# Order of the engines' work in the expert stage of an attention and mixture-of-experts kernel

**Profile.** The page is one execution under the profiler, slowest core; times in us unless marked ns, Lnnn a source line. Parts: engine busy times, 40 slices in busy tenths (PEclk is TensorE's granted clock), DMA queues, the critical chain, the costliest instruction groups (busy, mean ns, idle before and its releaser), DMA issues.

```text
span 711.2 us, 16483 instructions
## 1 busy us (share of the span) xinstructions
PE 676.8 (95%) x5070; PEld 580.4 (82%) x5071; DVE 497.9 (70%) x804; ACT 350.4 (49%) x783; POOL 239.2 (34%) x490
## 2 busy tenths in 40 slices
PE   7798989999999999999999889999999999899985
PEld 6677889898999989989987677888888888688863
DVE  5777798888888888887736638546677757595342
ACT  3554656656656656655424435224463636262220
POOL 3112434554411211211302434544444444353451
PEclk9899999999999999999999999999999999999997
DMA  9906997788676676642254779856979897835430
GB/s 317 326 25 141 224 249 183 198 213 211 161 196 147 159 196 149 151 135 66 66 181 120 216 212 247 220 109 172 275 183 285 211 259 215 227 101 117 107 84 32
DMA packets 69366, 125.97 MB, mean 177 GB/s; under 512 B 10574, under 2 KB 43598, under 8 KB 69200
## 3 DMA queue, kind: packets, MB, share of 16 engines
q1 hardware_dynamic: 43872, 84.62, 43.8%
q0 software_dynamic: 9616, 24.33, 11.4%
q10 hardware_dynamic: 15840, 16.52, 10.8%
HBM read 74.05 MB, written 14.09 MB: 124 GB/s over the span
## 4 chain that ended last, share of the span: by engine, by line
PE 78%; DVE 6%; DMA 5%; issue 4%; ACT 3%; ACTq 2%; POOL 1%; SPq 1%; DVEq 0%; POOLq 0%
PE banks L1427 70%; PE banks L1463 3%; DMA x_quads<-xs 2%; PE banks L1445 2%; ACT prob L721 1%; ACTq L832 1%; DMA q_sb<-q_t 1%; DVE hmax L1052 1%; DMA xs<-x_rows,rows_now 1%; DVE banks L1040 1%; DVE uT_lo L1035 1%; PE banks L1578 1%; DMA u_quads<-u_sb 1%; DMA prob_quads<-prob 0%; ACT rT_hi L843 0%
## 5 line engine op out<-in xcount | busy, mean ns | idle before, releaser
L1427 PE MATMUL banks<-slots_hi_lo,rT_hi 128*128 128x512 f32 x464 | 144.9, 394 | 2.5 <-DVE rT_lo L1239 2.4
L1427 PE MATMUL banks<-slots_hi_lo,xsT_hi 128*128 128x512 f32 x464 | 127.3, 397 | 7.6 <-issue 4.9
L1427 PEld LDWEIGHTS banks<-slots_hi_lo,xsT_hi 128*128 128x128 f32 x464 | 88.0, 191 | 28.3 <-issue 10.2
L1427 PEld LDWEIGHTS banks<-slots_hi_lo,rT_hi 128*128 128x128 f32 x464 | 87.5, 190 | 21.7 <-issue 3.2
L1427 PE MATMUL banks<-slots_hi_lo,rT_lo 128*128 128x512 f32 x232 | 91.0, 392 | 0.0
L1427 PE MATMUL banks<-wout_hi,uT_hi 128*128 128x264 f32 x384 | 81.4, 293 | 2.5 <-DVE probT L1031 1.3
L643 POOL DMA_DIRECT2D x_quads<-xs x112 | 63.5, 572 | 48.0 <-DMA xs<-x_rows,rows_now 38.1
L1427 PE MATMUL banks<-wout_hi,uT_lo 128*128 128x264 f32 x384 | 78.0, 285 | 0.0
L1427 PE MATMUL banks<-wout_lo,uT_hi 128*128 128x264 f32 x384 | 78.0, 285 | 0.0
L1427 PE MATMUL banks<-slots_hi_lo,xsT_lo 128*128 128x512 f32 x232 | 72.7, 395 | 0.0
L1239 DVE TENSOR_TENSOR rT_lo<-banks,rT_hi 128x1024 fp32r<-128x1024 f32 x29 | 35.5, 1225 | 49.0 <-ACT rT_hi L843 46.8
(11 more groups left out here) (183 smaller groups left out, 1236.5 us busy)
## 6 DMA issues: line engine op xcount, KB each, us to landing
raw_w<-experts SPq DMA_DIRECT2D x56, 512.0 KB, 5.3
r_quads<-r_sb ACTq DMA_DIRECT2D x104, 128.0 KB
u_quads<-u_sb SPq DMA_DIRECT2D x88, 128.0 KB, 3.4
v_sb<-v_win SPq DMA_DIRECT2D x24, 384.0 KB, 4.9
k_sb<-k_win SPq DMA_DIRECT2D x22, 384.0 KB, 3.8
prob_quads<-prob SPq DMA_DIRECT2D x63, 128.0 KB, 3.8
x_quads<-xs POOLq DMA_DIRECT2D x112, 64.0 KB
x_rows<-x SPq DMA_DIRECT2D x24, 264.0 KB, 2.1
```

Source lines behind the costliest of these rows:

```text
L1427: ins = mm(o, lhs, rhs(part, k, n), start=(k == first and lhs is not None and part == 0 and parts == (0, 1)), stop=(k == final and parts = ...
```

**Starting point.**

| what | us |
|---|---|
| time before, median of 3 runs (lowest to highest) | 707.28 (706.56 to 708.86) |
| span of the profiled execution | 711.2 |
| TensorE busy in it | 676.8 (95%) |
| VectorE busy | 497.9 (70%) |
| ScalarE busy | 350.4 (49%) |
| 450 to 500 us: TensorE busy, products started | 50.00, 223 (0.224 each) |
| first layer of the tile from 410.08 to the next product group | 6.97 (to 417.05) |
| first layer of the tile from 608.96 to the next product group | 6.95 (to 615.91) |
| second layer of the last tile but one, 689.39 to 696.83 | 7.44 |
| four issues of relu's transfers by ScalarE, from 603.70 | 2.56 |

**Task.**

```python
logits = x @ w_gate                       # 3072 x 8
e_idx = np.argmax(logits, axis=1)
# probs: softmax of the logits
gate_w = probs[np.arange(N), e_idx]
eom = 1.0 / (1.0 + np.exp(-(x @ w_output_gate)))
for e in range(E):                        # 8 experts
    mask = e_idx == e
    h = np.maximum(x[mask] @ w1[e], 0.0)  # 512 -> 1024
    ye = h @ w2[e]                        # 1024 -> 512
    out[mask] = gate_w[mask, None] * eom[mask, e, None] * ye
```

**Change tried.** Five things, all in the expert stage. VectorE does the turn of relu's rows first in a step, and the weight pieces ahead of `turn_x` of the tile after the next. The w2 pieces of expert 1 are made half in step 2 and half in step 3, where they were all in step 2. ScalarE makes relu's high part and the gate's exponentials ahead of the issues of relu's transfers. Live tiles are tested in pairs, with a second test inside the first. And TensorE takes four of the eight chunks of tile 2's second layer in step 3 and four in step 4, where it took five and three.

```diff
--- before.py
+++ after.py
@@ -407,8 +407,9 @@
             for t in range(begin, 6):
                 step(At(0, t))
             with eng.Fori(3, NTILE // 2) as n:
-                live(At(n, 0))
-                live(At(n, 1))
+                with eng.If(last >= (At(n, 0) + -LEAST).i):
+                    step(At(n, 0))
+                    live(At(n, 1))
             if final:
                 with eng.If(last % 2 == 0):
                     final(At(last // 2 + LEAST // 2, 0))
@@ -929,11 +930,11 @@
                 xt(t + 1)
                 if by_pe(t):
                     high_r(t)
-                else:
+                elif not by_pe(t + -1):
+                    high_r(t + -1)
+                gate_exp(t + 1)
+                if not by_pe(t):
                     quads_r(t)
-                gate_exp(t + 1)
-                if not by_pe(t) and not by_pe(t + -1):
-                    high_r(t + -1)
                 if isinstance(t.i, int) and t.i == 2:
                     pieces(1, 1)
                 split_next(act, pieces, t, found)
@@ -1364,10 +1365,10 @@
             gate_value(At(0, 0))
             gate_value(At(0, 1))
 
-            def pieces(part, e_next):
+            def pieces(part, e_next, which=range(W1C // CH)):
 
                 def emit(slot):
-                    for c in range(W1C // CH):
+                    for c in which:
                         hi = part * W1C + c * CH
                         dve.wait_ge(w_hi[part][c], e_next)
                         nc.vector.tensor_tensor(slot[:, EW + hi:EW + hi + CH], raw[part][:, c * CH:(c + 1) * CH],
@@ -1389,21 +1390,25 @@
 
             def step_c(t):
                 found = next_experts(dve, t)
+                if not by_pe(t) and not by_pe(t + -1):
+                    turn_r(t + -1)
                 xt(t + 1)
                 gate_max(t + 1)
                 if by_pe(t):
                     low_r(t)
                     result(t + -1)
                     gate_value(t + 1)
-                elif not by_pe(t + -1):
-                    turn_r(t + -1)
+                    pieces(1, 1, range(0, 2))
+                    turn_x(t + 2)
+                    return
+                if by_pe(t + -1):
+                    pieces(1, 1, range(2, W1C // CH))
+                else:
                     low_r(t + -1)
                     result(t + -2)
                     gate_value(t)
+                split_next(dve, pieces, t, found)
                 turn_x(t + 2)
-                if isinstance(t.i, int) and t.i == 2:
-                    pieces(1, 1)
-                split_next(dve, pieces, t, found)
 
             def ending(t):
                 turn_r(t)
@@ -1705,9 +1710,9 @@
             def step_c(t):
                 hidden(t, range(KD))
                 if by_pe(t + -1):
-                    expert_out(t + -1, range(0, 5))
+                    expert_out(t + -1, range(0, 4))
                 elif by_pe(t + -2):
-                    expert_out(t + -2, range(5, KF))
+                    expert_out(t + -2, range(4, KF))
                 else:
                     expert_out(t + -2)
```

**Forecast.** TensorE was taken to set the pace in the expert stage, so only its idle and slow products could be won. The terms 2.8 + 4.0 + 2.0 - 1.3 = 7.5 us gave 699.8 us, range 697.0 to 705.0.

**Effect.** The edit cost 1.2% of the run time.

The changed kernel takes 718.86 us (715.52 to 720.58, 6 runs), the kernel before 708.27 us (706.56 to 710.17, 6 runs). The ratio is 1.0122, with a 95% interval from 1.0096 to 1.0147: slower by about 1.2%.

A forecast was written before the change was run, and what follows sets the result against it.

The forecast's parts named there:

- This should cost about 1.3 us in all.: Expert stage: relu's transfers issued about 1.6 us later, next rows' turn up to 4.6 us later, costing about 1.3 us.
- I count 2.8 us won: Near 404 us: halved pieces remove a 3.59 us idle and slow products; tile 5's rows limit the gain to 2.8 us.
- 2.5 us and 1.5 us of slow products, 4.0 together: Near 604 us: pieces moved into VectorE's wait for rows win 2.5 us idle plus 1.5 us slow products, 4.0 us.
- 2.0 net: Tail: last second layer begins some 2.6 us earlier, less about 0.6 us, a net gain of 2.0 us.
- 0.6 us for one new wait and its slow products: Tail: deduction of about 0.6 us from the 2.6 us gain, for one new wait and its slow products.
- The strongest way to end slower ... 1.5 us each.: Late transfers delay relu and the turn in most of seven weight changes: 10.5 us, giving 709.0 us; chance of slower 0.06.

**Why the prediction was wrong.**

The prediction was 699.8 us, faster by 1.1%; the kernel became slower by 1.2% (718.86 us against 708.27). It saw the waits that the new order takes away, and most of those went; it priced far too low what the new order puts in series on VectorE and ScalarE.

In what follows, rows of a tile are split into a high part (a copy by ScalarE) and a low part (a subtraction by VectorE), and relu's rows likewise; VectorE also turns both; and at a change of expert both engines split the next weights, VectorE in four pieces of 4.6 us together.

**The main cause.** In a step with weight pieces, VectorE must make the low part of the next rows before TensorE can start the next first layer. In the kernel before, the low part came right behind the pieces, 4.5 us after they began; relu's turn (1.25 us) came behind the low part and the turn of x ahead of the pieces. The change puts pieces, turn of x and relu's turn in one line, 6.3 to 7.4 us to the low part. The slack was small: TensorE can start about 1.0 us after the low part begins, and in all steps with pieces of the kernel before but one it started 1.1 to 2.7 us after. The line also starts late. ScalarE's pieces now stand behind relu's high part and the four issues of its transfers, and VectorE waited 20.8 us in 11 times for them. From one turn of relu's rows to the next this ring took 11.79 us in the step followed, and TensorE's two layers take 10.88. VectorE's low part ended nine of TensorE's idles, 13.0 us in all; 7.5 of them are one idle in the early stretch (see below), the rest fell in steps with pieces and in one without.

Runs put a time on the parts, each as a ratio to the kernel before. With relu's turn first as the only change the kernel took 713.98 us against 709.00 (ratio 1.0068, 1.0041 to 1.0096). With ScalarE's new order beside it, 714.45 us (1.0077). With the whole change but the pieces put back behind the turn of x, 713.97 us (1.0079). With the pieces ahead of it too, which is the changed kernel, 718.86 us (1.0122, 1.0096 to 1.0147). So relu's turn ahead of the low part costs some 5 us and the pieces' place 3 to 5 more (the two intervals, 1.0052 to 1.0106 and 1.0096 to 1.0147, touch), 8 to 10 us of a measured 8.6 (by the ratio) to 10.6 us (by the medians).

**"This should cost about 1.3 us in all."** This is the step that failed: the price of issuing relu's transfers 1.6 us later and turning the next rows up to 4.6 us later. It counted late transfers alone and gave nothing to the line of work on VectorE, or to its wait for ScalarE's pieces. Between tile 8 and tile 28 nine steps went over 11.2 us, where two had. Seven are steps with pieces; in the other two the low part stood behind a turn of relu's rows that had waited 1.55 and 2.04 us for late transfers. That relu's transfers come late was right (its idle ended by them rose from 21.5 us in 5 times to 55.8 us in 10, 415 to 680 us). What this costs alone is not clear: with relu's turn first and the issues early the kernel took 711.86 us, with the issues late 714.45 us, and the intervals of the ratios overlap.

**"I count 2.8 us won" near 404 us.** Halving the early pieces was to take away tile 4's wait of 3.59 us, and it went. But TensorE then idled 7.47 us in one piece for tile 5 and ran at a granted clock of 0.50 in the next 5 us. The stretch from tile 3 to tile 7 lost 4.4 us. The prediction named tile 5's rows as the next limit but took from the trace before the time at which they landed, as if it were fixed. Their transfers were issued 3.8 us later, counted from tile 3's first layer, because their gather had not landed. The halved pieces most likely did that themselves: a piece made sooner lets the next weight load start sooner, and that load now goes out 0.8 us ahead of the gather, where it came 3.0 us behind it. But they are not the whole cause: with the early pieces put back whole in the changed kernel the stretch still took 48.7 us. Late issues of relu's transfers are the likely second part. Only the three kernels with neither, whole early pieces and early issues, took 45.5 to 46.3 us for the stretch; three with late issues alone took 48.5 to 49.8, and four with halved pieces 47.5 to 50.3, whichever way they issue.

**"2.5 us and 1.5 us of slow products, 4.0 together" near 604 us.** There a wait of 2.53 us behind the pieces was to go. In the profiled executions the two steps there went from 26.18 to 23.67 us, so 2.5 of the 4.0 came, and were spent in the other steps; TensorE still idled 1.48 us. The slow products of the kernel before had cost 1.7 us: the 24 took 7.17 us, and the 6.95 us of the table ended with the start of the last one. There may be a second error: the kernel before's profiled execution was a long one. In every other run here the time is 1.6 to 1.8 us above the span (719.17 and 717.4 for the changed kernel), so a span of 711.2 us is about 713 us, some 4.6 us over its median; the profile does not explain that the times are shorter than this span. Whether a typical execution has that wait is open. Its two steps were 4.4 us longer than two undisturbed ones, which would fit the excess; but two other kernels idled 2.12 and 2.86 us at the same tile with slow products behind, and one of them was profiled in a typical execution (714.10 us, its median 713.98).

**"2.0 net" in the tail.** The last second layer was to start 2.0 us earlier, and it did, counted from tile 28's first layer, so this part of the mechanism was right. The products behind the new 2.19 us wait took 7.48 us in place of 5.87, which gave 1.6 us back; 0.4 us was left. The term "0.6 us for one new wait and its slow products" was too small.

**"The strongest way to end slower ... 1.5 us each."** The way named was right in part: late relu transfers do set some steps. But it put all of its 10.5 us on them, and its 709.0 us was still 10 us short. Late transfers alone are not it: with their issues put back early in the changed kernel the time rose to 734.85 us, because relu's high part then stood behind the issues, VectorE's low part of relu waited for it (74.4 us in 23 times), and pieces and turn of x waited behind that. The Trainium skill (PSUM — Partial Sum Buffer, "Engine vs sequencer instructions") calls the queues of ScalarE, VectorE and GpSimdE strict FIFO. These runs agree: where both orders around relu's turn were put back (733.68 us), the high part began 1.64 us after its input was ready, behind the issues and the exponentials, and VectorE waited 58.6 us for it in all, against 8.6 us in the changed kernel.

What stays open: what share of the early stretch is due to the late issue of relu's transfers and what to the halved pieces, and how much varies from one execution to the next. Each stretch time is from one profiled execution, and the times of one kernel spread by some 7 us (704.7 to 712.1 us for the kernel before in 13 runs). The pairwise test was not run by itself; with the halved early pieces and the 4 + 4 split it made no difference (ratio 1.0079 with the three, 1.0077 without).

**What to carry to other kernels.**

When engines run in-order queues, write down, for the instruction that releases the busiest engine, everything that will stand ahead of it on its own engine, and compare the sum with the slack in each kind of step; moving work into one wait moves it ahead of something else. Where two engines hand work to each other, follow the ring through both and compare it with the step of the busiest engine: ScalarE's new order alone cost 17.5 us, and with VectorE's beside it 6. Work that ends sooner also frees its buffers sooner, so ask what transfer that starts, and ahead of which other. Before a wait in a trace is counted as gain, see whether the execution that was profiled is a typical one, and what the next wait behind it is.

**What the runs showed of the hardware.**

A short wait of TensorE was enough to bring its clock down for the products behind it, but the length of the wait alone did not decide it. After an idle of 3.59 us the granted clock was 0.66 in the next 5 us, and after 3.59 and 2.53 us the next 24 products took 7.20 and 7.17 us, where 5.44 us is the pace at 2.4 GHz; after 2.19 us it was 7.48 us to the result in place of 5.87; after 0.83 and 1.48 us nothing of the kind shows. In the expert stages of the ten traces no idle of 0.7 to 1.72 us was followed by a lower clock in the next 5 us, and all of 2.70 us and more were. In between it went both ways: in the kernel with both orders around relu's turn put back, 0.66 after 1.82 us and 1.00 after 2.34 us; in the one with steps 2 and 3 as before, 1.00 after 2.55 us.

Removing one wait and leaving the next made the lost time fall in one piece, 7.47 us, with a step of 13.90 us behind it.

Four issues of relu's transfers held ScalarE's queue for about 2.6 us in each step read here (2.66 us from 404.54 in the kernel before, 2.57 us from 568.27 in the changed one), and in the changed kernel ScalarE's weight pieces began only behind them, at 571.48. The transfers landed some 6 us after the last issue (issued until 548.35, and relu, which waited for them, at 554.25 us in the changed kernel).
